# Batch 0's attention: loads tied to points in TensorE's order, zero matmuls in two waits, w_in split inside tiles two and three

### What is the reference?

```python
for c in range(nc):                          # chunks of 32 queries
    k_full = np.concatenate([mem_k, k[:, :, l_start:r_end]], axis=2)
    v_full = np.concatenate([mem_v, v[:, :, l_start:r_end]], axis=2)
    scores = scale * np.matmul(q_c, k_full.transpose(0, 1, 3, 2))
    a = np.exp(scores - np.max(scores, axis=-1, keepdims=True))
    a = a / (np.sum(a, axis=-1, keepdims=True) + 1e-09)
    out[:, :, c_start:c_end] = np.matmul(a, v_full)
...
h = gelu_tanh(x @ w_in)
u, v = (h[..., :d_ff // 2], h[..., d_ff // 2:])
v_n = (v - mu) / np.sqrt(var + 1e-06) * g_ln
x = x + (u * (w_sg @ v_n + b_sg)) @ w_out
...
h = np.maximum(x[b, s] @ w1[e], 0.0)         # e: expert chosen for the token
out[b, s] = p[e] * (h @ w2[e])
```

### What was edited?

SyncE's loads of batch 0 now wait for points in the program: tile 2's queries and keys and the v half of w_in for the first transpose of probabilities, tile 3's queries and keys and tile 2's values for the second product with the values, and the rest for the scores of given tiles. The load of a tile can be split into its two parts. The u half of w_in and the later weights come after the scores of tile 5. The 36 bf16 matmuls are replaced by three f32 matmuls of zeros, and three more stand in two later places. TensorE's order in the first two tiles is written out, with the first half of the first v product moved behind two transposes. The four chunks of the v half are split two and two.

```diff
-        warm = sb("warm", [P, P], BF16)
+        warm = sb("warm", [P, P])
...
-        attention_chunks = [range(K)] + [range(0)] * (J - 2) + [range(K, NWIN)]
+        attention_chunks = [range(0), range(K // 2), range(K // 2, K)] + [range(0)] * (J - 4) + [range(K, NWIN)]
...
+            def load_qk(g):
                 if g >= NATT:
                     sp.wait_ge(s_av, g - NATT + 1)
...
+                sp.dma_start(att[g % NATT][:, 0:QK], att_in[g // J, g % J, :, 0:QK]).then_inc(s_qk[g % NATT], 16)
+
+            def load_v(g):
+                if g >= NATT:
+                    sp.wait_ge(s_av, g - NATT + 1)
+                sp.dma_start(att[g % NATT][:, QK:ATTW], att_in[g // J, g % J, :, QK:ATTW]).then_inc(s_att[g % NATT], 16)
...
-                for g in range(NATT if b else 0, J + (NATT - 1 if b + 1 < B else 0)):
-                    load_att(b * J + g)
-                    if b == 0 and g == 1:
-                        load_win(slice(FU, 2 * FU), s_winv)
-                    if b == 0 and g == J - 1:
-                        load_weights()
+                if b == 0:
+                    load_att(0)
+                    load_att(1)
+                    sp.wait_ge(s_probT_ps, 1)
+                    load_qk(2)
+                    load_win(slice(FU, 2 * FU), s_winv)
+                    sp.wait_ge(s_av, 2)
+                    load_qk(3)
+                    load_v(2)
+                    sp.wait_ge(s_scores, 4)
+                    load_v(3)
+                    load_qk(4)
+                    for g in range(4, J):
+                        sp.wait_ge(s_scores, g + 1)
+                        if g + 1 < J:
+                            load_qk(g + 1)
+                        load_v(g)
+                    load_weights()
+                    load_att(J)
+                    load_att(J + 1)
+                else:
+                    for g in range(NATT, J):
+                        load_att(b * J + g)
...
@@ ScalarE
-                    if j >= 2:
-                        copy_v(j - 2)
                     if b == 0:
                         for n in attention_chunks[j]:
                             high_weight(n)
+                    if j >= 2:
+                        copy_v(j - 2)
...
@@ VectorE
+                    if b == 0 and j == 2:
+                        for n in attention_chunks[j]:
+                            low_weight(n)
                     normalise(j)
-                    if b == 0:
+                    if b == 0 and j != 2:
                         for n in attention_chunks[j]:
                             low_weight(n)
...
@@ TensorE
+            def zeros(blocks):
+                mm(ps[:, X_T, 0:blocks * P], warm[:, :], warm[:, :].unsqueeze(1).to_broadcast([P, blocks, P]),
+                   start=True, stop=True)
...
-                        if b == 0 and i == 0:
-                            pe.wait_ge(s_wlo, K)
+                    if b == 0 and i == 0:
+                        pe.wait_ge(s_wlo, ks[-1] + 1)
...
-                    for _ in range(NWARM):
-                        mm(ps[:, 7, 0:P], warm[:, :], warm[:, :], start=True, stop=True)
+                    zeros(4)
+                    zeros(4)
+                    zeros(2)
                     scores(b, 0)
+                    zeros(4)
+                    zeros(4)
                     transpose_prob(b, 0)
-                for j in range(J):
+                    scores(b, 1)
+                    values(0)
+                    zeros(2)
+                    transpose_x(0)
+                    transpose_prob(b, 1)
+                    scores(b, 2)
+                    values(1)
+                    transpose_x(1)
+                    transpose_prob(b, 2)
+                    v_product(0, first)
+                for j in range(0 if b else 2, J):
```

More of the change, by code:

```diff
@@ L235, in build_program @@
         NCONST = 18 + B
-        NWARM = 36
         NFILL = 18
@@ L294, in _, with load_att @@
         def _(sp):
-            def load_att(g):
+            QK = QW + KW
+            def load_qk(g):
                 if g >= NATT:
                     sp.wait_ge(s_av, g - NATT + 1)
-                n, qk = g % NATT, QW + KW
-                sp.dma_start(att[n][:, 0:qk], att_in[g // J, g % J, :, 0:qk]).then_inc(s_qk[n], 16)
-                sp.dma_start(att[n][:, qk:ATTW], att_in[g // J, g % J, :, qk:ATTW]).then_inc(s_att[n], 16)
+                sp.dma_start(att[g % NATT][:, 0:QK], att_in[g // J, g % J, :, 0:QK]).then_inc(s_qk[g % NATT], 16)
[3 more added lines that the diff above has]
+                sp.dma_start(att[g % NATT][:, QK:ATTW], att_in[g // J, g % J, :, QK:ATTW]).then_inc(s_att[g % NATT], 16)
+            def load_att(g):
+                load_qk(g)
+                load_v(g)
             def load_raw(e, parts):
```

### What did one profiled run look like?

The page is one execution under the profiler, slowest core; times in us unless marked ns, Lnnn a source line. Parts: engine busy times, 40 slices in busy tenths (PEclk is TensorE's granted clock), DMA queues, the critical chain, the costliest instruction groups (busy, mean ns, idle before and its releaser), DMA issues.

```text
span 433.8 us, 9630 instructions
## 1 busy us (share of the span) xinstructions
PE 408.3 (94%) x3582; PEld 341.0 (79%) x3583; DVE 236.4 (55%) x412; ACT 191.3 (44%) x292; POOL 52.5 (12%) x71
## 2 busy tenths in 40 slices
PE   6479999999989999999998799999999999999992
PEld 5367889998778788999774688888888888888881
DVE  2646569275347625566588927951128283687110
ACT  2323667212214345343424528843258283785330
POOL 2100022000000002100002011210111312212110
PEclk9989999899999999999999999999999999999998
DMA  8739940000437250000764965991117648292110
GB/s 311 274 124 340 401 173 0 2 0 8 164 105 271 93 195 0 2 0 0 264 239 134 354 225 175 328 354 65 48 48 246 222 164 303 78 317 82 48 38 22
DMA packets 23677, 67.42 MB, mean 155 GB/s; under 512 B 1934, under 2 KB 1950, under 8 KB 23648
## 3 DMA queue, kind: packets, MB, share of 16 engines
q1 hardware_dynamic: 21024, 59.38, 38.4%
q0 software_dynamic: 2624, 7.63, 5.0%
HBM read 60.71 MB, written 7.08 MB: 156 GB/s over the span
## 4 chain that ended last, share of the span: by engine, by line
PE 90%; issue 3%; DVE 3%; DMA 1%; ACT 0%; DVEq 0%; POOL 0%; ACTq 0%; POOLq 0%
PE ps L971 25%; PE ps L974 24%; PE ps L975 24%; PE ps L1219 3%; PE ps L993 2%; PE ps L1024 2%; PE ps L1212 2%; PE ps L1006 2%; PE ps L1037 2%; PE ps L1090 1%; PE ps L1089 1%; DMA att<-att_in 1%; DVE experts L622 1%; PE ps L1116 1%; PE ps L1156 1%
## 5 line engine op out<-in xcount | busy, mean ns | idle before, releaser
L622 DVE TENSOR_TENSOR experts<-raw,experts 128x1024 f32 (+1 forms) x64 | 75.0, 1219 | 4.9 <-ACT experts L431 4.9
L431 ACT CAST experts<-raw 128x1024 f32 (+1 forms) x64 | 64.9, 1050 | 9.2 <-DMA raw<-w 6.5
L919 DVE TENSOR_TENSOR hT_lo<-ps,hT_hi 128x512 fp32r<-128x512 f32 x30 | 20.7, 691 | 80.7 <-ACT hT_hi L556 80.7
L971 PE MATMUL ps<-experts,hT_hi 128*128 x120 | 49.2, 410 | 1.2 <-DVE hT_lo L919 1.2
L974 PE MATMUL ps<-experts,xsT_hi 128*128 x120 | 48.1, 401 | 0.0
L971 PE MATMUL ps<-experts,xsT_hi 128*128 x120 | 46.9, 391 | 0.7 <-DVE xsT_lo L787 0.7
L975 PE MATMUL ps<-experts,hT_lo 128*128 x120 | 46.9, 391 | 0.0
L974 PE MATMUL ps<-experts,hT_hi 128*128 x120 | 46.9, 390 | 0.0
L975 PE MATMUL ps<-experts,xsT_lo 128*128 x120 | 46.7, 389 | 0.0
L397 POOL DMA_INDIRECT xs<-x,gidx x17 | 19.7, 1157 | 113.4 <-DMA x<-x_sb 54.6
L974 PE MATMUL ps<-wsg_lo,vn_hi 128*128 128x384 f32 x96 | 32.9, 342 | 0.0
(11 more groups left out here) (197 smaller groups left out, 807.6 us busy)
## 6 DMA issues: line engine op xcount, KB each, us to landing
raw<-w SPq DMA_DIRECT2D x32, 1024.0 KB, 5.9
att<-att_in SPq DMA_DIRECT2D x12, 768.0 KB, 5.0
att<-att_in SPq DMA_DIRECT2D x12, 512.0 KB, 6.7
x<-x_sb SPq DMA_DIRECT2D x12, 256.0 KB, 2.4
wsg_f<-w_sg SPq DMA_DIRECT2D x1, 2304.0 KB, 13.1
win_f<-w_in SPq DMA_DIRECT2D x2, 1024.0 KB, 8.5
wout_f<-w_out SPq DMA_DIRECT2D x1, 1024.0 KB, 15.2
woutT<-w_out_t SPq DMA_DIRECT2D x1, 1024.0 KB, 11.2
```

Source lines behind the costliest of these rows:

```text
L431: nc.scalar.copy(experts[:, ds(slot + place(c), CH)], raw[:, c * CH:(c + 1) * CH]).then_inc(s_hi, 1)
L622: nc.vector.tensor_tensor(experts[:, ds(slot + (place(c) + MAT // 2), CH)], raw[:, c * CH:(c + 1) * CH], experts[:, ds(slot + place(c), CH ...
L919: v.tensor_tensor(hT_lo[:, ks, :], ps[:, 3 + n, :].rearrange("p (k t) -> p k t", k=KF // 2), hT_hi[:, ks, :], ALU.subtract).then_inc(s_hT, 1)
L971: mm(bank, a_hi, b_hi, start=first, stop=False)
```

### How long did it take before?

| what | before |
|---|---|
| median of 3 runs (lowest to highest) | 435.7 us (432.54 to 436.33) |
| profiled execution, its own time | 435.51 us |
| its span in the profile | 433.8 us |
| TensorE matmul busy | 408.3 us, 94% |
| VectorE, ScalarE busy | 236.4 us, 191.3 us |
| 12 to 14 us: TensorE busy, DMA share | 0.00 us, 0.99 |
| 20 to 22 us: TensorE busy, DMA share | 0.27 us, 0.37 |
| 24 to 26 us: granted TensorE clock | 0.50 |
| 42 to 60 us: TensorE busy | 18.00 us |

### What did the forecast say?

The prediction took TensorE, working in sequence, as the bound: 6.1 + 1.1 - 3.9 - 0.4 = 2.9 us gained, about 3.4 with half of the third wait, giving 432.2 us, between 428.3 and 436.2.

### Faster or slower?

Run time went up by 1.7%.

| what | before | after |
|---|---|---|
| median | 436.01 us (4 runs, 432.54 to 437.6) | 441.8 us (4 runs, 439.31 to 444.75) |
| ratio, with its 95% interval | | 1.0173 (1.0097 to 1.0249) |
| profiled execution, its span | 435.51, 433.8 us | 440.89, 439.1 us |
| first u product of batch 0 begins | 52.13 us | 53.10 us |
| first transpose of x of batch 1 | 130.00 us | 129.39 us |

The kernel became slower, by 5.8 us in the medians. Ratios compare fast runs alone, for in some executions the same kernel is slower, and are not the quotients of the medians. The table says where the time went in the two profiled executions: batch 0 reaches its u product 0.97 us later, and batch 1's attention, which the diff does not reorder, takes 163.36 - 129.39 = 33.97 us where it took 157.59 - 130.00 = 27.59.

The account below looks back on a forecast made before the run.

Parts of the forecast that it names:

- Stops inside the values product are instructions behind bulk loads: Batch 0's attention: TensorE's idle times of 3.35, 2.75 and 0.99 us, 7.09 in all, are instructions arriving late behind loads.
- Holding the loads back removes the first two of these stops, 6.1 us: Batch 0's attention: later loads for tiles two and three remove the first two waits, 6.1 us, and perhaps the third.
- The split of w_in inside tiles two and three brings a wait of 3.9 us: Batch 0's first v product, second half: TensorE idles 3.9 us for the last two w_in chunks, cast after tile three's exponential.
- The zero matmuls bring back 1.1 us of slow transposes: Batch 0 up to about 27 us: zeros return half of 2.3 us lost in slow transposes, 1.1 us.
- The transposes of x ahead of the first v product cost 0.4 us: Batch 0: transposes of x now standing before the first v product cost some 0.4 us.
- everything behind batch 0 is TensorE in sequence: Behind batch 0's attention: TensorE works in sequence, so the gain of 2.9 us, or about 3.4, should reach the end.
- a gain of 2.9 to 3.4 us: Batch 0's attention: 6.1 + 1.1 - 3.9 - 0.4 = 2.9 us, about 3.4 with half of the third wait.
- its way to slower: Batch 0: instructions still late behind released loads, the new wait slows transposes, later weight loads delay the u product: 438.5 us.

### Why was the prediction wrong?

**The main cause of the slower time, as the traces show it, is a stop for instructions in batch 1, outside the code that was reordered.** TensorE's instructions arrive in pieces of 16,384 bytes (22 pieces, 0.36 MB in the profile's page), on a queue of their own beside the data on the DMA engines. The change replaced 36 warm-up matmuls by 12 in the trace, so 24 matmuls and as many weight loads fewer stand ahead of all later code. The borders between pieces stay where they were in the count, as the stops show: 449, 706, 961 and 1473 of TensorE's recorded instructions (its sequencer's among them) began before the ends of the four stops in the kernel before, 705, 1730 and 3266 before the three in the kernel after, all within one of multiples of 256 apart. So the code moved against them. In batch 1's attention, 130 us in, a piece is now needed just behind the issue of the load of the fourth tile (1.31 MB). It moves 5.04 us behind that issue, TensorE stops for 3.62 us inside a values product, and then works at a granted clock of 0.50. Batch 1's attention from the first transpose of x to the first u product takes 33.97 us instead of 27.59, 6.4 us more; the profiled span grew by 5.3 us and the median by 5.8. Two runs tie the stop to the count. The kernel before with nothing changed but 12 wider warm-up matmuls for 36 has the same stop in its trace, 3.61 us after the same 41 matmuls. The kernel after with 24 small matmuls ahead of batch 1 has none (27.71 us). The Trainium skill, page "Runtime: NRT & Kernel Launch", section "Instruction fetch mechanics", gives the blocks as 16 KiB or 256 instructions and calls the cost of crossing one mostly hidden. The traces agree with that size and not with that cost, up to 3.62 us where a load was ahead.

**"Stops inside the values product are instructions behind bulk loads": right.** The prediction read the 3.35, 2.75 and 0.99 us of idle time, put down to issue, in that way. In the trace before, a piece moved at 12.95 and at 20.59 us, 2.4 us before TensorE went on from the first two stops. The prediction called the DMA engines almost full during both; for the second that was a misreading: their share was 1.00 from 18 to 20 us, ahead of the stop, and 0.37 from 20 to 22. With the load of batch 1's fourth tile alone issued 1.8 us later relative to TensorE's work, the stop there fell from 3.62 to 0.89 us, and a new one of 2.36 us came at the next load.

**"Holding the loads back removes the first two of these stops, 6.1 us": nearly right in size, not shown in cause.** They and the third went; 1.05 us came back at a transpose of x. Over batch 0's attention the time put down to issue fell from 8.0 to 2.5 us, with 1.42 us at a new place. But with 12 wider warm-up matmuls for 36 and the loads of before it fell to 3.8 us already, and the u product began at 49.83 us. So the shorter count of instructions, which the prediction left out, gave most of such a fall by itself in that trace.

**"The split of w_in inside tiles two and three brings a wait of 3.9 us": right as a term, 4.00 us measured.** With all four chunks split in tile two the wait was 0.24 us and the u product began at 48.91 instead of 53.10 us, although the stop at the transpose of x grew from 1.05 to 2.42 us in that trace. So the wait, with the slower work behind it, cost 4 us or more. The stretch from 18 to 36 us ran at a mean granted clock of 0.72 with the wait, 0.81 without it, 0.91 in the kernel before.

**"The zero matmuls bring back 1.1 us of slow transposes": about right.** The first transposes of probabilities took 0.63 us instead of 1.09, though the granted clock reads 1.00 there in both kernels. Up to the first u product TensorE's work without the zeros fell from 35.53 to 34.68 us.

**"The transposes of x ahead of the first v product cost 0.4 us": too small.** The waits for x grew from 0.82 to 2.26 us, 1.46 of it at the second transpose, since the v product that had covered the wait now stands behind it, and the third tile's scores waited 0.68 us for their later load.

**The step that failed** is the sentence that everything behind batch 0 is TensorE in sequence, so that a gain of 2.9 to 3.4 us would reach the end: behind batch 0, batch 1's attention lost 6.4 us by the stop and the lower clock after it. The sum covered the waits of batch 0 alone, and even there the gain did not come: the u product began at 53.10 instead of 52.13 us. The waits fell by 1.5 us, the work by 0.85, and the zeros, which fill a part of the waits, took 3.2 us more than the old warm-up, which leaves about 1 us lost. The prediction named late instructions as its way to slower, at 438.5 us, but looked for them in batch 0 and not in the code behind. Without the two losses the time is below that of the kernel before: with all four chunks split in tile two and 24 small matmuls ahead of batch 1, the kernel took 432.19 us where on the same chip the kernel before took 434.99 and the kernel after 441.27.

What stays open: the count alone does not decide. With the split in tile two alone, and so the same TensorE instructions as in the kernel after, one trace had no stop, in an execution of 432.9 us, though the load was issued 1.14 us ahead of batch 1's first transpose of x in both; other executions took up to 440.95. When a piece is asked for is not in the trace, so what puts it ahead of the load or behind it is not shown. How much of the 5.8 us each part costs is not settled either. In the medians the shorter warm-up alone cost the kernel before 2.7 us (435.18 to 437.9, ratio 1.0065, 1.0017 to 1.0113); taken from the kernel after, the 24 small matmuls alone gained 3.0 and the split alone 3.7, with intervals of their ratios that overlap that of the kernel after. Of the edits to the kernel after, only both together, 9.1 us on another chip, are clear of the noise (ratios to the kernel before of 0.9934 and 1.0185, intervals 0.9901 to 0.9967 and 1.0127 to 1.0243).

### What carries over to other kernels?

Adding or removing instructions, even a warm-up, moves the points at which all later code needs its next piece of instructions. So after such an edit look for idle time put down to issue in the whole trace, beside the DMA queue of instructions, before crediting or blaming the edit's own place. Where a piece meets a bulk load, two things can be moved: the load's issue or the count of instructions. Here the later load only moved the stop (batch 1's attention took 33.04 us instead of 33.97), and the restored count removed it (27.71 us).

### What was not expected of the hardware?

- The stops lie whole multiples of 256 TensorE instructions apart, from kernel to kernel too: the kernel before with 12 wider warm-up matmuls stopped at 705, 1474, 1730, 3266 and 3522 instructions, the kernel after at 705, 1730 and 3266, the kernel before at 449, 706, 961 and 1473, to within one.
- A warm-up of 12 matmuls for 36 with as many columns took the same 4.02 us, but in its trace the kernel before then began its first u product 2.3 us earlier (49.83 us).
- The kernel before ran at a clock of 0.93 from 70 to 80 us and 0.90 from 80 to 90 with TensorE busy throughout; the kernel after had 1.00 there, and took 1.6 us less between the u product of batch 0 and batch 1. The change is not shown to be the reason: the kernel after with both edits had 0.83 from 70 to 80 us. No run explains it.
